# Tile 1 to tile pairs: g parts in the other half of their buffer, down products ahead of the fourth product, form steps one slot later

**Trace summary.** The page is one execution under the profiler, slowest core; times in us unless marked ns, Lnnn a source line. Parts: engine busy times, 40 slices in busy tenths (PEclk is TensorE's granted clock), DMA queues, the critical chain, the costliest instruction groups (busy, mean ns, idle before and its releaser), DMA issues.

```text
span 993.0 us, 13109 instructions
## 1 busy us (share of the span) xinstructions
PE 980.2 (99%) x4654; PEld 870.4 (88%) x4654; DVE 808.0 (81%) x883; ACT 722.4 (73%) x1040; POOL 32.6 (3%) x35
## 2 busy tenths in 40 slices
PE   9999988999999999999999999999999999999998
PEld 7888877888888888889999888888888888888997
DVE  7779777889799889888875777887887878888886
ACT  6787777788788888788886666666666666666664
POOL 6500000000000000000000000000000000000000
PEclk9999999999999999999999999999999999999999
DMA  9920302202302302203204522452533434434333
GB/s 355 340 37 1 64 21 87 52 22 52 108 3 62 114 0 57 100 1 106 64 2 163 143 106 95 134 132 96 154 85 143 122 94 149 129 96 133 112 100 92
DMA packets 137788, 97.54 MB, mean 98 GB/s; under 512 B 114048, under 2 KB 121216, under 8 KB 137728
## 3 DMA queue, kind: packets, MB, share of 16 engines
q1 hardware_dynamic: 137120, 96.26, 32.0%
q10 hardware_dynamic: 608, 0.49, 0.2%
HBM read 77.07 MB, written 19.66 MB: 97 GB/s over the span
## 4 chain that ended last, share of the span: by engine, by line
PE 97%; DVE 1%; DMA 1%; SPq 1%; ACT 1%; issue 1%; ACTq 0%
PE banks L1638 31%; PE banks L1896 21%; PE banks L1824 20%; PE banks L1764 17%; PE banks L1746 4%; PE banks L1657 2%; DMA early_qk<-k 1%; SPq L537 1%; PE banks L1929 0%; DVE h_second_tile L1406 0%; PE banks L1936 0%; DVE g_raw L1423 0%; ACT w_out_forms L864 0%; ACT g_raw L965 0%; PE banks L1691 0%
## 5 line engine op out<-in xcount | busy, mean ns | idle before, releaser
L1638 PE MATMUL banks<-x_parts,w_in_parts 128*128 128x512 f32 (+1 forms) x1152 | 275.2, 375 | 0.0
L1638 PEld LDWEIGHTS banks<-x_parts,w_in_parts 128*128 128x128 f32 x1152 | 215.6, 189 | 28.3 <-issue 0.7
L1896 PE MATMUL banks<-g_pair_parts,w_forms 128*128 128x512 f32 (+1 forms) x987 | 239.3, 375 | 0.0
L1824 PE MATMUL banks<-g_parts,w_out_parts 128*128 128x512 f32 (+1 forms) x960 | 229.7, 376 | 0.0
L1030 ACT ACTIVATE g_pair<-banks 128x512 f32<-128x512 f32 (+1 forms) x192 | 112.8, 588 | 128.6 <-PE banks L1638 121.7
L1896 PEld LDWEIGHTS banks<-g_pair_parts,w_forms 128*128 128x128 f32 x987 | 186.5, 189 | 22.1
L1824 PEld LDWEIGHTS banks<-g_parts,w_out_parts 128*128 128x128 f32 x960 | 182.3, 190 | 21.0
L1522 DVE TENSOR_TENSOR g_pair_parts<-g_forms,g_pair_parts 128x1024 fp32r<-128x1024 f32 (+1 forms) x96 | 115.1, 1200 | 24.8 <-ACT g_pair_parts L1039 24.7
L1764 PE MATMUL banks<-x_difference_parts,a_w_in 128*128 128x512 f32 (+1 forms) x480 | 127.4, 374 | 0.6 <-DVE h_second_tile L1406 0.6
L1039 ACT ACTIVATE g_pair_parts<-g_forms 128x1024 fp32r<-128x1024 f32 (+1 forms) x96 | 99.5, 1037 | 34.0 <-PE banks L1896 33.4
L1509 DVE TENSOR_TENSOR g_forms<-g_pair 128x1024 f32<-128x1024 f32 (+1 forms) x48 | 57.7, 1202 | 56.2 <-ACT g_pair L1030 56.1
(11 more groups left out here) (134 smaller groups left out, 1129.9 us busy)
## 6 DMA issues: line engine op xcount, KB each, us to landing
w_forms<-w_forms SPq DMA_DIRECT2D x48, 896.0 KB, 4.6
w_forms<-w_out_forms SPq DMA_DIRECT2D x4, 1792.0 KB, 5.7
early_qk<-q SPq DMA_DIRECT2D x23, 256.0 KB, 7.7
early_qk<-k SPq DMA_DIRECT2D x22, 256.0 KB, 8.1
y_raw<-y_rows SPq DMA_DIRECT2D x10, 512.0 KB, 3.5
x_parts<-y_raw SPq DMA_DIRECT2D x40, 128.0 KB, 4.7
out<-out_tile SPq DMA_DIRECT2D x40, 128.0 KB, 2.7
v_in<-v SPq DMA_DIRECT2D x36, 128.0 KB, 3.4
```

The costliest lines, as they stand in the source:

```text
L1638: mm = pe.matmul(dst, lhsT, rhs, start=first and n == 0, stop=last and n == len(todo) - 1)
L1824: mm = pe.matmul(y_bank(a, c)[:, 0:p.n], wout1[:, 2 * p.k + i, x, c * P:(c + 1) * P], by_turns(p.gp[:, y, h, 0:p.n]), start=first_of_bank, ...
L1896: mm = pe.matmul(m_banks[m][:, 0:u.n], ring[k % N_RING][:, form, x, :], by_turns(gp2[k % 2][:, y, operand, 0:u.n]), start=k == 0 and part ...
```

**Starting point.**

- time, median of 3 runs: 995.89 us (993.99 to 996.69)
- profiled execution: 994.85 us, span 993.0 us
- granted TensorE clock, mean: 0.997
- PE busy: 980.2 us (99% of the span)
- VectorE (DVE) busy: 808.0 us (81%)
- ScalarE (ACT) busy: 722.4 us (73%)
- chain that ended last: PE 97%, DVE 1%, DMA 1%, ACT 1%

**Computes.**

```python
def _attn_ref(q, k, v, tau):
    qn = q / (np.linalg.norm(q, axis=1, keepdims=True) + 1e-06)
    kn = k / (np.linalg.norm(k, axis=1, keepdims=True) + 1e-06)
    s = kn.transpose(0, 2, 1) @ qn / tau          # 256 x 256
    s = s - s.max(-1, keepdims=True)
    a = np.exp(s)
    a /= a.sum(-1, keepdims=True) + 1e-09
    return (v @ a).astype(np.float32)

def _moe_ref(x, w_in, w_out):                     # 256 -> 2048 -> 256
    h = x @ w_in
    g = np.where(h > 0.0, h, np.exp(np.minimum(h, 0.0)) - 1.0)
    return (g @ w_out).astype(np.float32)

def _moe2_ref(x, w_in, w_out):
    h = x @ w_in
    g = h * (1.0 / (1.0 + np.exp(-h)))
    return (g @ w_out).astype(np.float32)
```

**Change tried.** Four edits. The g parts of tiles 0 and 1 (gpn) and the raw sums of the folded weights (aw_raw) exchange halves of the g_parts buffers, so that tile 1's parts lie over the low parts of gp, not over its high parts. The high part of block 11 in the first two slots of the supers therefore waits for nothing of tile 1 any more, and the low part waits for tile 1's down products instead. In those two slots the twelfth down product moves from behind the fourth product to ahead of it. The steps that make the forms of w_out2 move: form_sums and form_plain_hi from slot 0 to slot 1, form_sums_hi and form_plain_lo from slot 1 to slot 2, form_sums_lo from slot 2 to slot 3, in each of the first four supers.

```diff
--- before.py
+++ after.py
@@ -31,7 +31,7 @@
 H11, H21, H12, H22 = range(4)
 K_X_HI, K_X_LO = ((5, 3), (6, 3)), 7
 D_PARTS = (0, 5, 12, 22, 24)
-D_PARTS_OF_TILE = (0, 3, 6, 11, 12)
+D_PARTS_OF_TILE = (0, 3, 6, 12, 12)
 N_DOWN = 24
 
 N_PRODUCTS = 7
@@ -104,8 +104,8 @@
         e_sb = place("g_raw_of_tile", [P, 2, 2 * T], F32, at_raw)
         at_gp = cursor[0]
         gp = [place(f"g_parts{b}", [P, 2, 4, T], F32R) for b in range(2)]
-        gpn = [place(f"g_tile_parts{b}", [P, 2, 2, T], F32R, at_gp + b * 16 * KB) for b in range(2)]
-        aw_raw = [place(f"a_w_in1_raw{c}", [P, PAIRS, 2 * P], F32, at_gp + 8 * KB + c * 16 * KB) for c in range(CB)]
+        gpn = [place(f"g_tile_parts{b}", [P, 2, 2, T], F32R, at_gp + 8 * KB + b * 16 * KB) for b in range(2)]
+        aw_raw = [place(f"a_w_in1_raw{c}", [P, PAIRS, 2 * P], F32, at_gp + c * 16 * KB) for c in range(CB)]
         at_wout1 = cursor[0]
         wout1 = place("w_out1_parts", [P, FB, 2, C], F32R)
         at_xp = cursor[0]
@@ -937,7 +937,7 @@
                 if p.j >= 2:
                     act.wait_ge(z_down11, p.j - 1)
                 else:
-                    act.wait_ge(p1_down, 2 * PAIRS - 1 + p.j)
+                    act.wait_ge(a_lo, 4)
                 act.activation(p.gp[:, 0, H11, 0:p.n], raw[:, H11, 0:p.n], ACT.Copy).then_inc(z_hi11, 1)
 
             def relu_21(p):
@@ -977,9 +977,9 @@
             def super_extras(s, k):
                 ahead = next_super(s)
                 if ahead:
-                    if k == 0:
+                    if k == 1:
                         form_plain_hi(s)
-                    if k == 1:
+                    if k == 2:
                         form_sums_hi(s)
                     if k == 5:
                         differences_hi(ahead, 0)
@@ -1424,6 +1424,8 @@
 
             def lo_11(p):
                 dve.wait_ge(z_hi11, p.j + 1)
+                if p.j < 2:
+                    dve.wait_ge(p1_down, 2 * PAIRS - 1 + p.j)
                 dve.tensor_tensor(p.gp[:, 1, H11, 0:p.n], raw[:, H11, 0:p.n], p.gp[:, 0, H11, 0:p.n].bitcast(F32),
                                   ALU.subtract).then_inc(z_lo11, 1)
 
@@ -1451,13 +1453,13 @@
                     y_copy(2 * s.number - 2, 1)
                 if ahead:
                     if k == 0:
-                        form_sums(s)
                         v_transpose(2 * ahead.number)
                     if k == 1:
+                        form_sums(s)
+                    if k == 2:
                         form_plain_lo(s)
-                    if k == 2:
+                    if k == 3:
                         form_sums_lo(s)
-                    if k == 3:
                         v_transpose(2 * ahead.number + 1)
                     if k == 4:
                         differences(ahead, 0)
```

**After the run.** Faster: a run takes 0.71% less time than it did.

| | before | after |
|---|---|---|
| median of 4 runs | 995.49 us (993.99 to 996.69) | 988.30 us (987.76 to 988.98) |
| ratio | | 0.9929, 95% interval 0.9912 to 0.9946 |
| span of the profiled execution | 993.0 us | 986.0 us |
| granted TensorE clock, mean | 0.997 | 1.000 |

The change makes the kernel 7.2 us faster. Behind the hand-over nothing moves: from 200 to 500 us TensorE is busy throughout in both.

The account below looks back on a forecast made before the run. TensorE was taken as the limit in almost the whole span, idle 5.0 us at the hand-over. 4.6 us of idle time plus 1.7 us of clock gave 6.3 us less: 989.6 us, range 987.3 to 992.6.

Parts of the forecast that it names:

- The wait for the first seed: Hand-over, slot 0: the seed copy into bank_12 (L914) moves up 2.6 us, taking nearly all of TensorE's 2.7 us wait.
- The second slot: Hand-over, slot 1: the seed copy again comes about 2.6 us earlier; TensorE's 2.3 us wait shrinks to some tenths.
- The form casts leave slot 0: ScalarE, slot 0: plain form casts (the first 0.62 us) no longer precede relu_second, part of the seed's 2.6 us.
- VectorE's form work counted as nothing: VectorE's form steps move from slots 0, 1, 2 to 1, 2, 3; same sum of work, so no gain counted.
- The order of the twelfth product: TensorE at the hand-over: the twelfth down product fills the gap before the fourth product, gaining 0.2 us.
- The half clock: After the second wait, TensorE's 3.00 us at granted clock 0.50 goes with the idle stretch: 1.7 us, likely, not sure.
- The strongest way to slower: Slots 1 to 3, all four groups: form steps delay VectorE, seeds 0.8 us late, 999.2 us; chance of slower 0.02.

**Why the prediction was right.**

**What was forecast, and came.** The forecast was 989.6 us (6.3 us less than the 995.89 then known), range 987.3 to 992.6; it came to 988.30 us, 7.2 us less than the 995.49 of before. The main cause: at the hand-over from tile 1 to the tile pairs TensorE waits for a seed copy by ScalarE, and ScalarE was kept from its work on the second column by the high part of block 11, which waited for the last down product of tile 1. With the g parts in the other half of the buffer, the products ahead of the fourth and VectorE's form sums out of the way, two whole slots, from one seed copy of bank_21 to the second next, take 17.09 us instead of 22.61, and the half-clock stretch behind them is gone. These are 5.5 us and 1.7 us, in the traces together 7.20 us, the whole gain.

**The wait for the first seed: right.** It was read as 2.6 us too late, by the start of the second column's ReLU at 145.4 us where the sum was there at 142.8. After, the ReLU starts 0.03 us behind the sum, and the seed comes 8.26 us after that of the slot before, instead of 10.86: 2.6 us. With the halves alone exchanged the kernel took 990.99 us, 4.5 us less than before, the largest gain of one edit; the twelfth product moved alone gave nearly as much (991.74 us), since it too lets the high part go earlier. Both figures hold the half clock's part.

**The second slot: right in the sum, a wrong share.** Of the wait for the second slot's seed some tenths were to remain. The wait fell from 2.36 us to nothing by the matmuls' records, and the smaller waits for bank_21's seed (0.5 us) and for the column's sum (0.6 us), of which 0.2 us was counted, fell to 0.2 and 0. Idle time went down by 5.5 us where 4.6 was forecast; the 0.9 us lies in these small waits, and in the seed waits' going to 0.3 instead of 0.6 us.

**"The form casts leave slot 0" as a part of the gain, and VectorE's form work counted as nothing: wrong.** The prediction let ScalarE's form casts delay the ReLU, and moved VectorE's steps at no price or gain. With the high part no longer waiting, the casts lie in the 1 us in which ScalarE waits for the column's sum anyway: with them moved back to slot 0 the ReLU still waits 0.17 us for the sum. What moving the form steps is worth, 1.1 us (989.40 us with them back), is VectorE's: its four form sums, 1.5 us, stood ahead of the ELU of the second column and of block 21, on which the seed of bank_21 waits, by itself and behind the second column's high part on ScalarE, which waited 0.90 us for that ELU. With VectorE's steps alone put back the kernel took 989.55 us, the same. The two engines' shares had been confused because in the kernel before the casts did stand between the late high part and the ReLU; only once the wait is gone are they free. The gain was read off the timeline of before, where two causes stood one behind the other.

**The order of the twelfth product: counted at 0.2 us, worth 1.8 us.** With it put back alone the kernel took 990.08 us. It was seen as a filler of the gap ahead of the fourth product. But after the exchange the low part of block 11 waits for this product, and VectorE, in program order, holds everything behind it: it waited 1.29 us there. The exchange has not removed the wait for tile 1, it has moved it from ScalarE to VectorE, and the order of the product is what makes it short. The prediction did not follow the wait to its new place. That its sum was nevertheless close is in part luck: it assumed without a reason that the other seed's chain keeps up, and it does so only thanks to the two edits that it priced at 0.2 us and at nothing.

**The parts do not add.** Of the 22.61 us that the two slots take, alone they save 2.8 (halves), 2.4 (order) and 1.2 us (forms), in sum 6.4; together 5.5. Undone one at a time they cost 1.9, 1.7 and 1.0 us, in sum 4.7.

**The half clock: right as a mechanism and in size.** The prediction took 1.7 us, as likely; from the third to the seventh slot the kernel before takes 39.75 us and the kernel after 38.08, 1.7 us less. With ScalarE delayed on purpose so that TensorE idled for 2.0 us once, 2 of 5 runs had the loss; with 5.3 us at once, 11 of 11; with two idle stretches of about 2 us each, 7 of 11; in the kernel before 47 of 47 runs had a clock of 0.998 or less, in the kernel after none of 4. In the eight kernels whose profile has no idle stretch at a seed over 1.7 us, the kernel after among them, it was none of 40. With the form steps alone moved, three runs without it had a median of 992.84 us and eight with it 994.63 us: 1.8 us. The Trainium skill, page "TensorE: Matmul & The Clock Gate", part 1, says that the clock gate has two settings, half and full, and that the number of slow matmuls at a kernel's start differs between executions of one kernel. The granted 0.50 over 9 matmuls agrees with the first. The second is said of the start; in the middle of the kernel the two groups of runs, 1.8 us apart, show a like difference between executions. Why the kernel before has it always and the one delayed twice, with 4.5 us of waiting for that seed against 5.0, in 7 of 11 runs, stays open.

**The strongest way to slower did not happen.** It was that the form steps, now in the slots of the copies of y, hold VectorE back in all four groups, for 999.2 us. But TensorE is busy for the whole of 200 to 500 us in both kernels. With the steps late in the first group only, the kernel took 988.58 us: in the later groups the move neither costs nor gives anything.

**What to carry to other kernels.**

A wait that is taken off one engine often lands on another: after exchanging buffers, ask which operation waits for the old contents now, and what stands behind it in that engine's program order. Work of a slot that is not urgent cost here only where it stood ahead of a step on the chain that was already late: the casts on ScalarE nothing, the form sums on VectorE 1.1 us. Find out for each engine by itself, from the time that the engine idles right behind that work, since in a profile with two causes in a row both look guilty. The Trainium skill, page "Perfetto Trace Analysis", section "Optimization Strategy", advises to go through the gaps of the engine that one optimizes and to find what each waits for. The traces here agree with that, and it has to be done again after each step: behind the gap at the seed of bank_12 (5.0 us) lay one at the seed of bank_21, 0.5 us before and 2.4 us once the first was closed with the halves alone.

**What was not expected of the hardware.**

The half clock is not a fixed consequence of an idle stretch. At 2 us of idle time it comes in some executions of a program and not in others (2 of 5 runs, clock 0.998 against 1.000). One profile alone would have told a wrong story: the profiled execution of the kernel with the form steps alone had none, 8 of its 11 runs had. The mean granted clock of each run, at three digits, sorts them. Where a trace has the stretch, it cost nearly the same in three kernels: 1.7 us behind idle stretches of 2.7 and 2.4 us, 1.7 us behind one of 2.0 us, 1.5 us behind one of 5.3 us. Between groups of runs the difference is 1.8 us with the form steps alone and 2.4 us with ScalarE delayed once (two runs against three), and with ScalarE delayed in two slots the groups overlap; whether the price itself varies so is not shown.
